# Feed-forward of an attention and gating kernel: three spans of 512 tokens instead of two batches of 768

**Trace summary.** How to read it: one execution, slowest core, us unless ns; L and a number is a source line. 1 busy time by engine, 2 the same in 40 slices (tenths; PEclk the granted TensorE clock), 3 DMA queues, 4 the chain that set the end, 5 groups by cost and what they waited for, 6 DMA issues and landing times.

```text
span 718.0 us, 12506 instructions
## 1 busy us (share of the span) xinstructions
PE 699.3 (97%) x3988; PEld 603.2 (84%) x3988; DVE 404.4 (56%) x734; ACT 316.0 (44%) x614; POOL 393.8 (55%) x451
## 2 busy tenths in 40 slices
PE   6799999999999899999999999999999999999997
PEld 4666666676666599999999999989999999999996
DVE  5788998989998434522454444434452245444443
ACT  5777887887776311111343333431111134334332
POOL 4676877778675823414665545463341465554541
PEclk9899999999999999999999999999999999999999
DMA  8235334433512211102131222323111212112202
GB/s 230 83 98 146 106 92 130 136 93 101 149 41 102 77 66 46 30 36 70 56 89 58 58 64 80 105 78 140 44 34 31 76 49 86 58 58 70 76 15 88
DMA packets 25115, 58.30 MB, mean 81 GB/s; under 512 B 3476, under 2 KB 5524, under 8 KB 25096
## 3 DMA queue, kind: packets, MB, share of 16 engines
q1 hardware_dynamic: 23368, 54.92, 25.8%
q10 hardware_dynamic: 1728, 3.15, 1.2%
HBM read 51.40 MB, written 3.15 MB: 76 GB/s over the span
## 4 chain that ended last, share of the span: by engine, by line
PE 86%; DVE 8%; issue 4%; DMA 1%; ACT 1%; SPq 0%; DVEq 0%; POOL 0%
PE bank L912 22%; PE bank L914 22%; PE bank L913 22%; PE bank L851 7%; PE bank L837 6%; PE bank L868 4%; PE bank L871 3%; DVE pt L657 2%; DVE minus_max L699 2%; DVE k_mask L647 2%; PE bank L824 1%; DVE x_low L692 1%; DMA both_raw<-k_t 0%; DMA q_mask<-k_mask 0%; DVE row_sum_eps L672 0%
## 5 line engine op out<-in xcount | busy, mean ns | idle before, releaser
L350 POOL TENSOR_TENSOR gate_cell<-identity 1x1 f32<-1x1 f32 x145 | 28.7, 198 | 296.2 <-PE bank L914 236.5
L425 POOL TENSOR_TENSOR ring_low<-ring_raw,ring_high 128x512 fp32r<-128x512 f32 (+2 forms) x52 | 106.9, 2055 | 4.3
L493 ACT ACTIVATE weights<-bank,minus_max 128x768 f32<-128x768 f32 x96 | 86.6, 902 | 40.5 <-DVE minus_max L699 35.1
L699 DVE TENSOR_REDUCE minus_max<-bank 128x1 f32<-128x768 f32 x96 | 91.7, 955 | 20.9 <-PE bank L871 19.8
L390 POOL TENSOR_SCALAR weights<-weights,row_inv,row_uniform 128x768 f32<-128x768 f32 x96 | 97.2, 1019 | 0.0
L912 PE MATMUL bank<-x_high,ring_high 128*128 x288 | 96.3, 334 | 0.0
L914 PE MATMUL bank<-x_high,ring_low 128*128 x288 | 96.2, 334 | 0.0
L913 PE MATMUL bank<-x_low,ring_high 128*128 x288 | 96.2, 334 | 0.0
L837 PE MATMUL bank<-identity,weights 128*128 128x128 f32 x576 | 84.3, 280 | 5.5 <-DVE pt L657 3.9
L914 PE MATMUL bank<-y_high,ring_low 128*128 128x384 f32 x256 | 86.2, 337 | 0.0
L913 PE MATMUL bank<-y_low,ring_high 128*128 128x384 f32 x256 | 86.2, 337 | 0.0
(11 more groups left out here) (94 smaller groups left out, 1330.2 us busy)
## 6 DMA issues: line engine op xcount, KB each, us to landing
ring_raw<-w_up SPq DMA_DIRECT2D x12, 768.0 KB, 4.3
ring_raw<-w_in SPq DMA_DIRECT2D x32, 256.0 KB, 2.7
out_raw<-w_out SPq DMA_DIRECT2D x32, 256.0 KB, 2.6
q_raw<-q_t SPq DMA_DIRECT2D x16, 384.0 KB, 4.7
k_raw<-k_t SPq DMA_DIRECT2D x16, 384.0 KB, 5.6
both_raw<-q_t SPq DMA_DIRECT2D x16, 192.0 KB, 3.2
both_raw<-k_t SPq DMA_DIRECT2D x16, 192.0 KB, 3.4
v_raw<-v_r SPq DMA_DIRECT2D x16, 192.0 KB, 2.4
```

The costliest lines, as they stand in the source:

```text
L425: nc.gpsimd.tensor_tensor(ring_low[n][:, 0:cols], ring_raw[n][:, 0:cols], ring_high[n][:, 0:cols].bitcast(F32), ALU.subtract).then_inc(rin ...
L493: nc.scalar.activation(weights[:, i, :].rearrange("p (j k) -> p j k", j=2), bank[:, 2 * (i % 2):2 * (i % 2) + 2, 0:HALF], ACT.Exp, bias=mi ...
L699: nc.vector.tensor_reduce(minus_max[:, s:s + 1], bank[:, 2 * (i % 2):2 * (i % 2) + 2, 0:HALF], AX.XY, ALU.max, negate=True).then_inc(max_r ...
```

**Starting point.**

| what | value |
|---|---|
| time, median of 3 (lowest, highest) | 719.15 us (718.08, 719.95) |
| profiled execution, its own time | 719.83 us |
| its span in the profile | 718.0 us |
| granted TensorE clock, mean share of full | 0.993 |
| PE busy | 699.3 us, 97% of the span |
| DVE, ACT, POOL busy | 56%, 44%, 55% |
| gate of one half, 128x384: clamp, shifted relu, sum | 553, 573, 847 ns |
| matmuls of the feed-forward with 384 columns | 864 up, 288 middle, 768 hidden |
| matmuls of the feed-forward with 512 columns | 576 mix |

**Reference program.**

```python
def attention(q, k, v, proj):          # (2, 8, 768, 64) each; proj 64 x 6
    scores = q @ k.T / sqrt(64), -1e9 where the 6 sign bits of q @ proj and k @ proj differ
    return softmax(scores) @ v
x = attention(...)                      # as 1536 tokens x 512
h = maximum(maximum(x @ w1, x @ w2), x @ w3)      # 512 -> 768
y = h @ w_out                                     # 768 -> 512
z = y @ w_in                                      # 512 -> 2048
g = where(z >= 1, z, where(z <= -1, 0, (z + 1)**2 / 4))
out = g @ w_out2                                  # 2048 -> 512
```

**Patch.** The feed-forward runs in three spans of 512 tokens over both batches together, so that every matmul in it has 512 columns; the weights are streamed three times. The tokens are addressed across the batches, and the order of the heads is changed so that both batches are finished together. The sums of an up chunk use banks 4 to 6 for even chunks and 0 to 2 for odd ones, the middle product banks 4 and 5, hidden 6 and 7, mix 0 to 3. The gate works on a whole chunk of 512 columns at a time, with four pairs of `g` buffers; each mix follows its hidden product by two chunks more. A buffer of 32 bytes is put in so that the large buffers behind it start at a multiple of 64 bytes. In the diff "..." marks lines left out; semaphores with one count for each half become single ones.

```diff
+    SPAN = 512
+    SPANS = BATCH * S // SPAN
+    OWN = SPAN // P
+    OWNERS = 4
...
+    spare = sb("spare", [P, 8])
...
+    def up_bank(n, m):
+        return bank[:, (4, 0)[n] + m, 0:SPAN]
+
+    def mid_bank(n):
+        return bank[:, 4 + n, 0:SPAN]
...
+    def side_bank(n):
+        return bank[:, 6 + n, 0:SPAN]
+
+    x_tokens, x_rest = (x[:, :, :].rearrange("p (d b) s -> p d (b s)", b=BATCH) for x in (x_high, x_low))
...
# SyncE: order of the heads
+        def source(h):
+            return DC * BATCH * ((h // 2) % BATCH) + 2 * (h // (2 * BATCH)) + h % 2
...
# GpSimd: last weights, then the next span's cut_ring
-                pool.wait_ge(mixed, FF_CHUNKS * b + c + 1)
+                pool.wait_ge(mixed, FF_CHUNKS * b + c + OWNERS)
...
# VectorE: after the last heads
         for pair in (PAIRS - 2, PAIRS - 1):
             dve.wait_ge(x_high_ready, pair + 1)
             nc.vector.tensor_tensor(x_low[:, pair, :], x_sum[:, :], x_high[:, pair, :].bitcast(F32),
                                     ALU.subtract).then_inc(x_low_ready, 1)
-        for j in two:
-            nc.vector.memset(credit[:, 7:8], 0.0).then_inc(side_free[j], 1)
-            dve.wait_ge(side_free[j], 1)
+        nc.vector.memset(credit[:, 7:8], 0.0).then_inc(side_free, 2)
+        dve.wait_ge(side_free, 2)
...
# VectorE: gate of one chunk
+                    nc.vector.tensor_scalar(work_a[:, n, :], side_bank(n), -1.0, 1.0,
                                             ALU.max, ALU.min).then_inc(clamped, 1)
-                    if before[j] is not None:
-                        cut_gate(unit + j, 1 - j, before[j])
-                    dve.wait_ge(squared, unit + (j + 1))
-                    nc.vector.tensor_tensor(work_c[:, j, :], work_a[:, j, :], work_b[:, j, :],
+                    dve.wait_ge(squared, unit + 1)
+                    nc.vector.tensor_tensor(work_c[:, n, :], work_a[:, n, :], work_b[:, n, :],
                                             ALU.add).then_inc(g_ready, 1)
+                    dve.wait_ge(g_high_ready, unit + 1)
+                    nc.vector.tensor_tensor(g_low[own][:, :], work_c[:, n, :], g_high[own][:, :].bitcast(F32),
+                                            ALU.subtract).then_inc(g_low_ready, 1)
...
# TensorE: up, middle
+        with pe.Fori(0, SPANS) as b:
...
+                    if n == 0:
+                        pe.wait_ge(side_free, FF_CHUNKS * b + 2)
+                    else:
+                        for j in two:
+                            pe.wait_ge(out_copied[j], 2 * b + 1)
                     pe.wait_ge(ring_low_ready, STREAMED * b + chunk + 3)
+                    pe.wait_ge(sums_free, UP_CHUNKS * b + chunk + 1)
+                    for m in range(3):
+                        for d in range(DC):
+                            if m == 0 and d == DC - 1:
+                                pe.wait_ge(x_low_ready, PAIRS + 1)
...
+                    pe.wait_ge(h_low_ready, UP_CHUNKS * b + (UP_CHUNKS - 1))
...
+                        if k == UP_CHUNKS - 1:
+                            pe.wait_ge(h_low_ready, UP_CHUNKS * b + UP_CHUNKS)
...
# TensorE: hidden and mix
+            hidden(0, 0, first=True)
+            hidden(1, 1)
+            hidden(2, 0)
+            mix(0, 0, start=True)
+            hidden(3, 1)
+            mix(1, 1)
+            with pe.Fori(OWNERS, FF_CHUNKS - OWNERS + 1, OWNERS) as f:
+                for own in range(OWNERS):
+                    hidden(f + own, own % 2)
+                    mix(f + own - 2, (own - 2) % OWNERS)
+            mix(FF_CHUNKS - 2, OWNERS - 2)
+            mix(FF_CHUNKS - 1, OWNERS - 1, stop=True)
```

More of the change, by code:

```diff
@@ L132, in program @@
         *[(f"out_low{i}", [P, D_OUT], F32R) for i in range(2)],
[L133 to L142, removed]
+        ("h_high", [P, UP_CHUNKS, SPAN], F32R),
+        ("h_low", [P, UP_CHUNKS, SPAN], F32R),
+        ("y_high", [P, MID_CHUNKS, SPAN], F32R),
+        ("y_low", [P, MID_CHUNKS, SPAN], F32R),
+        *[(f"g_high{i}", [P, SPAN], F32R) for i in range(OWNERS)],
+        *[(f"g_low{i}", [P, SPAN], F32R) for i in range(OWNERS)],
+        ("work_a", [P, 2, SPAN], F32),
+        ("work_b", [P, 2, SPAN], F32),
+        ("work_c", [P, 2, SPAN], F32),
+        ("staged", [P, OWN, D_OUT], F32),
     ]
@@ L161, in program @@
     out_raw, out_high, out_low = ([f[f"{n}{i}"] for i in two] for n in ("out_raw", "out_high", "out_low"))
-    g_high, g_low = ([f[f"{n}{i}"] for i in range(3)] for n in ("g_high", "g_low"))
+    g_high, g_low = ([f[f"{n}{i}"] for i in range(OWNERS)] for n in ("g_high", "g_low"))
     h_high, h_low, y_high, y_low = (f[n] for n in ("h_high", "h_low", "y_high", "y_low"))
@@ L221, in program @@
     ring_low_ready = sem("ring_low_ready")
-    chunk_summed = [sem(f"chunk_summed{i}") for i in two]
+    chunk_summed = sem("chunk_summed")
     last_loaded = [sem(f"last_loaded{i}") for i in two]
@@ L229, in program @@
     up_max = sem("up_max")
-    sums_free = [sem(f"sums_free{i}") for i in two]
+    sums_free = sem("sums_free")
     h_high_ready = sem("h_high_ready")
@@ L234, in program @@
     y_low_ready = sem("y_low_ready")
-    side_free = [sem(f"side_free{i}") for i in two]
+    side_free = sem("side_free")
     clamped = sem("clamped")
@@ L242, in program @@
     out_summed = sem("out_summed")
+    out_copied = [sem(f"out_copied{i}") for i in two]
     out_stored = sem("out_stored")
-    SUMS_USES = UP_CHUNKS + GROUP
     block = keep(nc.Block())
@@ L303, in _ @@
         for n in two:
-            prepare(2 + n, n, False)
-        with sp.Fori(2, PAIRS) as pair:
+            prepare(2 + n, n, source(2 + n))
+        with sp.Fori(1, DC) as d:
             for n in two:
-                prepare(2 * pair + n, n, True)
+                prepare(4 * d + n, n, 2 * d + n, 2 * d + (DC * BATCH - 2 + n))
+            for n in two:
+                prepare(4 * d + (2 + n), n, 2 * d + (DC * BATCH + n), 2 * d + n)
         move_high(HEADS - 1, 1)
@@ L313, in _ @@
             sp.wait_ge(attended, HEADS - 3 + n)
-            load_values(HEADS - 2 + n, n)
+            load_values(source(HEADS - 2 + n), n)
         sp.wait_ge(ring_low_ready, 2)
-        for b in range(BATCH):
+        for b in range(SPANS):
             def load_ring(source, c, at, n):
@@ L337, in _ @@
                     load_ring(w_mid, c + n, c + (UP_CHUNKS + n), n)
-            with sp.Fori(0, FF_CHUNKS - 1, 2) as c:
+            first_in = UP_CHUNKS + MID_CHUNKS
+            for n in two:
+                load_ring(w_in, n, first_in + n, n)
+            sp.wait_ge(x_low_ready, PAIRS + 2)
+            load_last(0, 0)
+            with sp.Fori(2, FF_CHUNKS - 1, 2) as c:
                 for n in two:
-                    load_ring(w_in, c + n, c + (UP_CHUNKS + MID_CHUNKS + n), n)
-                    sp.wait_ge(x_low_ready, PAIRS + 2)
-                    load_last(c + n, n)
+                    load_ring(w_in, c + n, c + (first_in + n), n)
+                    load_last(c + (n - 1), 1 - n)
+            load_last(FF_CHUNKS - 1, 1)
     @block.gpsimd
@@ L446, in _ @@
             before = UP_CHUNKS + MID_CHUNKS
-            cut_ring(0, before, IN_COLS, 0)
+            for n in two:
+                cut_ring(n, before, IN_COLS, n)
             with pool.Fori(0, FF_CHUNKS - 3, 2) as c:
[L449 to L455, removed]
+                for n in two:
+                    cut_ring(c + (2 + n), before, IN_COLS, n)
+                    cut_last(c + n, n)
+            for n in two:
+                cut_last(FF_CHUNKS - 2 + n, n)
     @block.scalar
@@ L558, in _ @@
         round_out(PAIRS - 1)
-        with act.Fori(0, BATCH) as b:
-            with act.Fori(0, UP_CHUNKS) as c:
-                for j in two:
[L563 to L567, removed]
+        with act.Fori(0, SPANS) as b:
+            with act.Fori(0, UP_CHUNKS - 1, 2) as c:
+                for n in two:
+                    act.wait_ge(chunk_summed, STREAMED * b + c + (n + 3))
+                    nc.scalar.activation(work_a[:, n, :], up_bank(n, 0), ACT.Copy).then_inc(up_copied, 1)
+                    act.wait_ge(sums_free, UP_CHUNKS * b + c + (n + 3))
+                    high_of(h_high[:, bass.ds(c + n, 1), :].rearrange("p a q -> p (a q)"),
+                            work_c[:, n, :]).then_inc(h_high_ready, 1)
@@ L589, in _ @@
[L589 to L600, removed]
@@ L601, in _ @@
-            for t in range(TILES):
-                act.wait_ge(sums_free[t // GROUP], SUMS_USES * b + (UP_CHUNKS + t % GROUP + 2))
-                act.dma_start(out[bass.ds(b, 1), t].rearrange("a p o -> (a p) o"),
+                    act.wait_ge(chunk_summed, STREAMED * b + c + (UP_CHUNKS + n + 3))
+                    high_of(y_high[:, bass.ds(c + n, 1), :].rearrange("p a q -> p (a q)"),
+                            mid_bank(n)).then_inc(y_high_ready, 1)
+            with act.Fori(0, FF_CHUNKS - OWNERS + 1, OWNERS) as c:
+                for own in range(OWNERS):
```

(169 more changed lines are left out.)

77 lines of the change are left out of this document (23 added, 54 removed).

**After the run.** The kernel now needs 1.8% more time.

The changed kernel takes 731.75 us (median of 4 runs, 730.82 to 733.01) against 719.11 us: a ratio of 1.0176, with a 95% interval of 1.0159 to 1.0193. It is 12.6 us slower, where 2.9 us were forecast; the profiled execution took 731.88 us, with a span of 730.1 us.

A forecast was written before the change was run, and what follows sets the result against it. The prediction took the feed-forward to be bound by TensorE, through the distance between matmul starts and every new wait. Its terms, -5.7 + 3.1 + 4.5 + 1.0 = +2.9 us, set against 719.15 us, gave 722.0 us, between 716.0 and 728.0.

The forecast's parts named there:

- The first up chunk waits for bank 6: Feed-forward start: TensorE waits for a credit VectorE gives only after its last split, about 3.1 us including the credit.
- At the two span ends TensorE waits for GpSimd: GpSimd's 7.7 us of cutting outlasts two mixes of 5.45 us; TensorE waits about 2.25 us, twice: 4.5 us.
- The middle product's last rows: They wait for the maximum of a whole 512 chunk, perhaps 0.3 us in each of three spans: 1 us.
- The gate's chain between VectorE and ScalarE: A chunk's gate, now one unbroken chain, estimated at 4.3 to 5.3 us against 5.4 us of matmuls; it raised the range.
- a saving of the wide matmuls: Feed-forward: 1,440 wide matmuls for 1,920 narrow ones save 4.9 us, nearer 6.5 without unevenness; 5.7 taken.

**Why the prediction was wrong.**

The direction was right, slower; the size was not: 722.0 us forecast, within 716 to 728, and 731.75 measured.

The waits were forecast well. The first up chunk waits for bank 6 until VectorE has split the last heads: 3.1 us forecast, 3.4 in the trace. At the two span ends TensorE waits for GpSimd, which cuts the last output weights and then the next span's first chunk: 4.5 forecast, 4.5 measured. The middle product's last rows: 1.0 forecast, 0.8 measured. The gate's chain between VectorE and ScalarE, named as a risk, is not among TensorE's waits in the trace of the changed kernel.

The forecast was a sum of these waits less a saving of the wide matmuls, 2.9 us in all. In the trace the feed-forward took 13.5 us more, so 10.6 us were missed, nearly all in three steps: 4.4 by the clock, 3.1 by the saving, and 3.0 by short holdups.

What failed was, first, that a wait was priced by its own length. TensorE came out of the 3.4 us wait at half its clock: a granted clock of 0.50 (1.2 GHz) for 5.4 us, with matmuls 0.427 us apart instead of 0.227, which cost 2.8 us more; behind one span end it cost another 1.6. That it is the idle time was shown: with spare matmuls put into the unchanged wait, the clock stayed at 1.00, the first chunk ran at 0.227 us, and the profiled execution was 2.6 us shorter in the feed-forward (730.11 us in the median, 1.6 less). With the bank sets exchanged, so that the first chunk needs no bank that is still in use, the wait and the lower clock behind it both went and the kernel took 725.78 us, 6.0 less. The Trainium skill, "TensorE: Matmul & The Clock Gate", Part 1, says that the array's clock is passed in full or by half, by how busy the engine has been. The rows agree, 0.50 behind the wait, 1.00 where it was kept busy.

Second, the term of the matmuls was mis-sized. The prediction took one rate for all 512-column matmuls, 0.227 to 0.228 us, read from the last product of the kernel before, and from it a saving of 4.9 to 6.5 us, 5.7 in the sum. After the change, the matmuls that stream h or y started 0.2333 us apart, those that stream x 0.2268, so the saving was 2.6 us. The place of the buffers sets this: with every buffer of the feed-forward but x and the rings of weights moved by 64 bytes, all matmuls started 0.227 us apart and the kernel took 724.75 us, 7.0 less. In its trace 5.8 us are the spacing, 2.7 a clock that was lower for fewer matmuls behind the same waits, which no run explains, and longer holdups took 1.1 back. Without the alignment to 64 bytes the kernel took 732.61 us, so that part of the change bought nothing here. In that sense the forecast was too low on what wide matmuls can save: at 0.227 us throughout they would save 466.1 - 457.7 = 8.4 us (466.1 us is the feed-forward's matmuls before the change, by their starts).

Third, the prediction put the restarts behind the waits and the short holdups between products at nothing; they took 3.0 us. The costliest are at the last mix of each span, 1.0 us together, and around the wait before the middle product's last rows, 0.8 us beside the 0.8 of the wait itself.

The main cause of the 12.6 us is thus new idle time of TensorE, 8.7 us at the start, at the span ends and in the middle product, and the half clock behind it, 4.4 us, against a saving that the place of h and y had cut from 8.4 us to 2.6. With the banks exchanged and the buffers moved, the kernel took 720.59 us, 1.0019 times the one before (1.0003 to 1.0036). In its trace the clock stayed full throughout the feed-forward, and what the wider matmuls save went into the span ends, about 5 us with their restarts, and about 4.3 us of smaller waits and holdups.

Taking the waits at the span ends out brought nothing in the one way that was tried. With four pairs of buffers for the output weights GpSimd finished in time, but the kernel took 731.32 us: GpSimd's long subtraction now ran beside VectorE's sum of the last gate, which took 3.65 us instead of 0.69, and TensorE waited 5.1 us for the gate instead.

Two things stay open. The runs show that a move of 64 bytes sets the rate of the matmuls, but not why. The last product's moving and stationary buffers always lie at the same offset modulo 512 bytes, and from its seventh matmul on its rate was 227 ns at the very offsets at which y, whose weights lie 64 or 96 bytes further, took 233 and 234; that points to the distance between the two operands, which no run changed by moving the weights. The width counts as well: before the change, at 96 bytes' distance, matmuls of 384 columns lost 0.5 ns with y and 3.2 with h, those of 512 columns over 7, so the trace before did not show the slower rate. The price of the clock is the other open thing. Of six traces with waits of about 2.3 us at both span ends, two had the lower clock behind the first, two behind the second and two behind neither; behind the 3.4 us wait at the start it lasted for 12 starts in the changed kernel and 7 in three others. No run explains it.

**What to carry to other kernels.**

A new wait of a TensorE that is otherwise always busy can cost more than its length (3.4 us of wait brought 2.8 us of lower clock here), so give the first product of a stage banks and buffers that are free when the stage before ends. A rate read from another product's matmuls, or from another width, need not hold for a new shape, so give it a range. Afterwards compare streams of equal width in one trace: where they differ by a few per cent with nothing else to explain it, a shift of the buffers by 64 bytes is worth a run. When a tail of one engine is moved earlier, ask what other engine's work it will run beside.

**What the runs showed of the hardware that was not expected.**

- The distance between matmuls of equal shape depends on where their operands lie: 234.1, 233.2 and 227.2 ns for y at 32, 64 and 128 modulo 512 bytes, with the weights' buffers at 128 each time. Where the moving and the stationary buffers lay at the same offset, it was 227 at all three (mix, from its seventh matmul on).
- The slower pace reaches a little into the next product: in the changed kernel the first six matmuls of a mix behind a hidden product are also slower (229 to 235 ns on average, by their position), the others 227.
- The clock fell to 0.50 behind some waits of 2.3 us and stayed at 1.00 behind others as long.
- A VectorE sum of two SBUF operands that began 0.39 us after a 3.50 us GpSimd subtraction took 3.65 us instead of 0.69.
